# First head's operands copied part by part, gate logits a unit later, a rewritten routing chain and a split last down product

### Which function is being tuned?

```python
x = bucketed_attention(q, k, v, proj)      # 2 batches, 8 heads, 768 x 64; equal sign buckets of 6 bits only
x = x.transpose(0, 2, 1, 3).reshape(1536, 512)
h = x @ w_in                               # 512 x 2048
x = (h * sigmoid(1.702 * h)) @ w_out       # 2048 x 512
logits = x @ w_gate + log1p(exp(x @ w_noise)) * noise   # 8 experts
top2 = two largest; weights = softmax of the two
for e, k in experts x 2:
    rows = top2[:, k] == e
    out[rows] += weight * (maximum(x[rows] @ w1[e], 0) @ w2[e])   # 512 x 1024, 1024 x 512
```

### What was edited?

Pair 0 of the attention: proj is loaded first, k on the scalar queue; each high or low part is copied as soon as it exists, the second head's half of the low copies goes through the scalar queue, and V, pair 1 and the first weight chunk are loaded after the masks. ScalarE writes the scaled high part of q directly. TensorE runs 11 small matmuls first, and then the bit products of the high parts before those of the low ones. The logits of a row tile are taken two units after its transposes and not one. In the routing chain, roundings to a multiple of 128 are made by adding and taking off a large number, several operations are fused or left out, each one-hot OHP is made in 12 compares against a per-partition scalar, PCOL's products are made on ScalarE, and IDX comes ahead of STEPX and ENDS. There are fewer filler matmuls. The first expert tile is transposed, split and multiplied in two halves, held in two banks. In the last step the down product of the tile before is in two parts, with the transposes of the last hidden rows between them.

```diff
+        def first_x(k):
+            return (TX, Y2)[k][:, 0:DM // 2].rearrange("p (c n) -> p c n", n=P)
...
+            sp.dma_start(PSF[:, :, :].rearrange("p w r -> p (w r)"), proj).then_inc(proj_loaded, 16)
             load_q(0)
-            load_k(0)
-            sp.dma_start(PSF[:, :, :].rearrange("p w r -> p (w r)"), proj).then_inc(proj_loaded, 16)
+            sp.wait_ge(q_high, 1)
+            place(QA[0], A, QHI, A, asm_a)
+            place(QB[0], A, QHI, A, asm_a)
+            sp.wait_ge(k_high, 1)
+            place(KA[0], C, KHI, A, asm_a)
+            place(KB[0], A, KHI, A, asm_a)
+            sp.wait_ge(q_low, 1)
+            place(QA[0], C, QLO, A, asm_a)
+            sp.wait_ge(k_low, 1)
+            place(KA[0], A, KLO, A, asm_a)
+            masks_a(0)
+            masks_b(0)
             load_v(0)
+            load_q(1)
+            load_k(1)
             load_chunk(0, 0, w_in[:, 0:F], w_out, 0, 0)
-            for p in range(PAIRS):
+            for p in range(1, PAIRS):
                 if p >= 2:
...
                     load_sums(p - 2)
-                if p:
-                    load_v(p)
+                load_v(p)
                 if p + 1 < PAIRS:
...
                 masks_b(p)
-                if p % 2 == 0 and p // 2 + 1 < CPE:
-                    load_chunk(0, p // 2 + 1, w_in[:, 0:F], w_out, 0, 0)
+                if p % 2 and (p + 1) // 2 < CPE:
+                    load_chunk(0, (p + 1) // 2, w_in[:, 0:F], w_out, 0, 0)
...
+            act.dma_start(KF[:, :], kt[0]).then_inc(k_loaded, 16)
             act.wait_ge(q_loaded, 16)
-            act.activation(QF[:, :], QF[:, :], ACT.Copy, scale=SCALE).then_inc(q_scaled, 1)
+            act.activation(QHI[:, :], QF[:, :], ACT.Copy, scale=SCALE).then_inc(q_high, 1)
             for m in range(2):
                 key_bits(m)
+            first, second = slice(0, D), slice(D, P)
+            act.wait_ge(q_low, 1)
+            for dst, to, src in ((QA[1], second, QHI), (QB[1], first, QHI), (QA[1], first, QLO)):
+                act.dma_start(dst[to, :].bitcast(F32), src[second, :].bitcast(F32)).then_inc(asm_bq, 16)
+            act.wait_ge(k_low, 1)
+            for dst, to, src in ((KA[1], second, KLO), (KA[1], first, KHI), (KB[1], first, KHI)):
+                act.dma_start(dst[to, :].bitcast(F32), src[second, :].bitcast(F32)).then_inc(asm_bk, 16)
             def act_step(g):
...
             act.activation(RB[3][:, :], RB[2][:, :], ACT.Exp).then_inc(gap_exp, 1)
+            for c in range(TOPK):
+                act.wait_ge(cols_ready, 2 * c + 1)
+                act.activation(MVI[:, 1, c, :, :], OHT[:, c, :, :], ACT.Copy, scale=PCOL[:, :]).then_inc(pcols_ready, 1)
+            def x_first():
+                act.wait_ge(tx_half, 1)
+                act.activation(TXH[:, 0:DC // 2, :], first_x(0), ACT.Copy).then_inc(xh_half, 1)
+                act.wait_ge(tx_ready, 1)
+                act.activation(TXH[:, DC // 2:DC, :], first_x(1), ACT.Copy).then_inc(xh_ready, 1)
...
-            def h_part(i):
+            def h_part(i, last=False):
                 act.wait_ge(th_ready, i + 1)
                 for k in range(2):
+                    if last and k:
+                        act.wait_ge(tile_done, i + 1)
                     act.activation(h_half(THH, k), th_half(k), ACT.Copy).then_inc(hh_ready, 1)
...
                     x_part(i + 1)
-                if not first:
+                if not first and not last:
                     store_tile(i - 1)
-                h_part(i)
-            x_part(0)
+                h_part(i, last)
+                if last:
+                    store_tile(i - 1)
+            x_first()
             step(0, first=True)
...
             dve.tensor_copy(KHI[:, :], KF[:, :]).then_inc(k_high, 1)
-            dve.wait_ge(q_scaled, 1)
-            dve.tensor_copy(QHI[:, :], QF[:, :]).then_inc(q_high, 1)
+            dve.wait_ge(q_high, 1)
+            dve.scalar_tensor_tensor(out=QLO[:, :], in0=QF[:, :], scalar=SCALE, in1=QHI[:, :].bitcast(F32),
+                                     op0=ALU.mult, op1=ALU.subtract).then_inc(q_low, 1)
             dve.wait_ge(k_high, 1)
             dve.tensor_tensor(KLO[:, :], KF[:, :], KHI[:, :].bitcast(F32), ALU.subtract).then_inc(k_low, 1)
-            dve.wait_ge(q_high, 1)
-            dve.tensor_tensor(QLO[:, :], QF[:, :], QHI[:, :].bitcast(F32), ALU.subtract).then_inc(q_low, 1)
             dve.wait_ge(odd_ready, 1)
...
                             y_transposed(t)
-                        if k3 == 1:
+                        if k3 == 2:
                             logits_out(t)
...
+            then(dve.memset(MB[:, NT:NT + 1, :], 0.0))
             dve.scalar_tensor_tensor(out=RA[0][:, :, :], in0=xn, scalar=-1.0, in1=xn, op0=ALU.mult, op1=ALU.max)\
                .then_inc(abs_ready, 1)
-            then(dve.tensor_scalar(RA[4][:, :, :], xn, 0.0, None, ALU.max))
             dve.wait_ge(exp_ready, 1)
-            dve.tensor_scalar(RA[2][:, :, :], RA[1][:, :, :], 1.0, None, ALU.add).then_inc(one_plus, 1)
+            dve.tensor_scalar(RA[2][:, :, :], RA[1][:, :, :], 1.0, 1.0 + 2.0 ** -23, ALU.add, ALU.max).then_inc(one_plus, 1)
             dve.wait_ge(one_plus, 1)
             then(dve.tensor_scalar(RA[5][:, :, :], RA[2][:, :, :], -1.0, None, ALU.add))
-            then(dve.tensor_scalar(RA[6][:, :, :], RA[5][:, :, :], 0.0, None, ALU.is_equal))
-            then(dve.tensor_tensor(RA[7][:, :, :], RA[5][:, :, :], RA[6][:, :, :], ALU.add))
-            then(dve.reciprocal(RA[8][:, :, :], RA[7][:, :, :]))
+            then(dve.reciprocal(RA[8][:, :, :], RA[5][:, :, :]))
             then(dve.tensor_tensor(RA[9][:, :, :], RA[8][:, :, :], RA[1][:, :, :], ALU.mult))
             dve.wait_ge(ln_ready, 1)
-            then(dve.tensor_tensor(RA[10][:, :, :], RA[3][:, :, :], RA[6][:, :, :], ALU.add))
-            then(dve.tensor_tensor(RA[11][:, :, :], RA[10][:, :, :], RA[9][:, :, :], ALU.mult))
-            then(dve.tensor_tensor(RA[12][:, :, :], RA[11][:, :, :], RA[4][:, :, :], ALU.add))
+            then(dve.tensor_tensor(RA[11][:, :, :], RA[3][:, :, :], RA[9][:, :, :], ALU.mult))
+            then(dve.scalar_tensor_tensor(out=RA[12][:, :, :], in0=xn, scalar=0.0, in1=RA[11][:, :, :],
+                                          op0=ALU.max, op1=ALU.add))
             then(dve.tensor_tensor(RA[13][:, :, :], RA[12][:, :, :], NZ[:, :, :], ALU.mult))
...
             dve.tensor_tensor(RB[2][:, :], RB[1][:, :], RB[0][:, :], ALU.subtract).then_inc(gap_ready, 1)
-            then(dve.memset(MB[:, :, :], 0.0))
             dve.tensor_tensor(MB[:, 0:NT, :], RA[15][:, :, :], RA[17][:, :, :], ALU.add).then_inc(picks_ready, 1)
...
             dve.wait_ge(ranks_ready, 1)
-            then(dve.tensor_scalar(RI[0][:, :], LP[:, NT * E:(NT + 1) * E], float(P - 1), None, ALU.add))
-            then(dve.tensor_scalar(RI[1][:, :], RI[0][:, :], P.bit_length() - 1, None, ALU.arith_shift_right))
-            then(dve.tensor_copy(RC[0][:, :], RI[1][:, :]))
-            then(dve.tensor_tensor(RT[:, :, :], TRI[:, :, :],
-                                   RC[0][:, :].rearrange("p (o e) -> p o e", o=1).to_broadcast([P, E, E]), ALU.mult))
-            then(dve.reduce_sum(RC[1][:, :], RT[:, :, :], AX))
-            then(dve.tensor_tensor(RC[2][:, :], RC[1][:, :], RC[0][:, :], ALU.subtract))
+            then(dve.tensor_scalar(RC[3][:, :], LP[:, NT * E:(NT + 1) * E], NEXT, ROUND, ALU.add, ALU.add))
             then(dve.scalar_tensor_tensor(
-                out=RA[18][:, :, :], in0=RC[2][:, :].rearrange("p (o e) -> p o e", o=1).to_broadcast([P, NT, E]),
-                scalar=float(P), in1=LP[:, 0:NT * E].rearrange("p (t e) -> p t e", e=E), op0=ALU.mult, op1=ALU.add))
+                out=RT[:, :, :], in0=RC[3][:, :].rearrange("p (o e) -> p o e", o=1).to_broadcast([P, E, E]),
+                scalar=-ROUND, in1=TRI[:, :, :], op0=ALU.add, op1=ALU.mult))
+            then(dve.reduce_sum(RC[2][:, :], RT[:, :, :], AX))
+            then(dve.tensor_tensor(RA[18][:, :, :], RC[2][:, :].rearrange("p (o e) -> p o e", o=1).to_broadcast([P, NT, E]),
+                                   LP[:, 0:NT * E].rearrange("p (t e) -> p t e", e=E), ALU.add))
             for c, picked in ((0, RA[15]), (1, RA[17])):
...
             then(dve.reduce_sum(SF[:, :, :], RP2[:, :, :, :], AX))
-            then(dve.tensor_copy(SI[0][:, :, :], SF[:, :, :]))
-            then(dve.tensor_scalar(SI[1][:, :, :], SI[0][:, :, :], P - 1, None, ALU.bitwise_and))
-            then(dve.tensor_copy(PI[:, :, :], SI[1][:, :, :]))
+            then(dve.tensor_scalar(WR[0][:, :, :], SF[:, :, :], -NEXT, ROUND, ALU.add, ALU.add))
+            dve.scalar_tensor_tensor(out=WR[1][:, :, :], in0=WR[0][:, :, :], scalar=-ROUND, in1=SF[:, :, :],
+                                     op0=ALU.add, op1=ALU.subtract).then_inc(rows_ready, 1)
+            dve.wait_ge(rows_ready, 1)
...
-            iop = IOP[:, :].rearrange("p (o n) -> p o n", o=1).to_broadcast([P, NT, P])
```

(122 more changed lines are left out.)

### What did one profiled run look like?

How to read it: one execution, slowest core, us unless ns; L and a number is a source line. 1 busy time by engine, 2 the same in 40 slices (tenths; PEclk the granted TensorE clock), 3 DMA queues, 4 the chain that set the end, 5 groups by cost and what they waited for, 6 DMA issues and landing times.

```text
span 959.3 us, 14586 instructions
## 1 busy us (share of the span) xinstructions
PE 917.2 (96%) x4980; PEld 783.1 (82%) x4980; DVE 413.9 (43%) x687; ACT 345.6 (36%) x639; POOL 520.4 (54%) x259
## 2 busy tenths in 40 slices
PE   3999999999999999999999889999999999999995
PEld 2999999999788877777777768888888888888884
DVE  2999999999622232223222555222222222222221
ACT  2888888888522121112111302222222221112220
POOL 1667866765293000000039059897939398894653
PEclk8999999999999999999999889999999999999998
DMA  8657576555480010001040612654132325231683
GB/s 229 167 137 179 126 198 171 132 125 145 145 301 1 1 44 0 1 1 45 1 176 0 220 45 69 196 229 149 72 134 87 116 104 197 91 141 47 182 222 55
DMA packets 47624, 112.24 MB, mean 117 GB/s; under 512 B 6325, under 2 KB 6409, under 8 KB 47562
## 3 DMA queue, kind: packets, MB, share of 16 engines
q1 hardware_dynamic: 35338, 85.66, 29.1%
q0 software_dynamic: 6176, 14.43, 6.2%
q10 hardware_dynamic: 6048, 11.27, 3.1%
HBM read 68.69 MB, written 24.42 MB: 97 GB/s over the span
## 4 chain that ended last, share of the span: by engine, by line
PE 87%; DVE 7%; ACT 2%; issue 1%; DMA 1%; SPq 1%; POOLq 0%; ACTq 0%; DVEq 0%
PE PT L1275 6%; PE O L1289 6%; PE Y L1547 6%; PE Y L1549 6%; PE H L1526 6%; PE H L1528 6%; PE H L1527 6%; PE Y L1548 6%; PE HP L1366 5%; PE HP L1368 5%; PE HP L1367 5%; PE YP L1386 4%; PE YP L1388 4%; PE YP L1387 4%; PE SP L1264 3%; PE SP L1265 3%
## 5 line engine op out<-in xcount | busy, mean ns | idle before, releaser
L577 POOL TENSOR_TENSOR W<-RAW,NIL 128x2048 fp32r<-128x2048 f32 (+1 forms) x44 | 144.8, 3292 | 242.0 <-DMA RAW<-in_w_dram 241.9
L630 POOL TENSOR_TENSOR W<-RAW,W 128x2048 fp32r<-128x2048 f32 (+1 forms) x44 | 184.8, 4199 | 3.4
L1000 DVE TENSOR_TENSOR HP<-HP,SG 128x512 f32<-128x512 f32 x48 | 33.6, 699 | 166.5 <-ACT SG L806 166.5
L1547 PE MATMUL Y<-W,THH 128*128 x248 | 99.5, 401 | 2.0 <-DVE THL L1194 2.0
L915 DVE TENSOR_TENSOR PLO<-PT,PHI 128x512 fp32r<-128x512 f32 x144 | 98.0, 685 | 6.8 <-ACT PHI L764 4.5
L1526 PE MATMUL H<-W,TXH 128*128 x248 | 99.3, 400 | 0.4 <-DVE TXL L1188 0.4
L873 ACT ACTIVATE THH<-TH 128x512 fp32r<-128x512 f32 x62 | 33.7, 596 | 180.0 <-DVE STG L1199 161.6
L1549 PE MATMUL Y<-W,THL 128*128 x248 | 97.0, 391 | 0.0
L1528 PE MATMUL H<-W,TXL 128*128 x248 | 96.8, 390 | 0.0
L1527 PE MATMUL H<-W,TXH 128*128 x248 | 96.7, 390 | 0.0
L1548 PE MATMUL Y<-W,THH 128*128 x248 | 96.5, 389 | 0.0
(11 more groups left out here) (220 smaller groups left out, 1905.9 us busy)
## 6 DMA issues: line engine op xcount, KB each, us to landing
RAW<-in_w_dram SPq DMA_DIRECT2D x32, 1024.0 KB, 10.1
result_slots<-ZERO SPq DMA_DIRECT2D x1, 7936.0 KB
result_slots<-STG ACTq DMA_DIRECT2D x31, 256.0 KB
RAW<-in_w_in_dram SPq DMA_DIRECT2D x4, 1024.0 KB, 7.1
RAW<-in_w_out_dram SPq DMA_DIRECT2D x4, 1024.0 KB, 5.6
QF<-in_qt_dram SPq DMA_DIRECT2D x8, 384.0 KB, 5.3
KF<-in_kt_dram SPq DMA_DIRECT2D x8, 384.0 KB, 3.1
VF<-in_vt_dram SPq DMA_DIRECT2D x8, 384.0 KB, 5.3
```

Source lines behind the costliest of these rows:

```text
L577: pool.tensor_tensor(out, src, nil.to_broadcast(shape), ALU.add).then_inc(done, 1)
L630: pool.tensor_tensor(W[:, bass.ds(part + WPART + off, size)], RAW[slot * 2 + which][:, bass.ds(off, size)], W[:, bass.ds(part + off, size) ...
L1547: pe.matmul(Y2[:, :], THH[:, c, :], wh, start=(c == 0), stop=False)
```

### What were the times without the change?

| what | value |
|---|---|
| time, median of 3 runs | 961.54 us (961.39 to 962.83) |
| the profiled execution | 961.1 us, span 959.3 us |
| TensorE (PE) busy | 917.2 us, 96% |
| VectorE, ScalarE, GpSimd busy | 413.9, 345.6, 520.4 us |
| first products of the bits, first scores | start at 8.69 and 18.32 us |
| last logits copied out, first expert product | start at 539.69 and 567.37 us |
| granted clock, 18.3 to 26 us | 0.55 of full speed |
| granted clock, 559 to 562, 562 to 565, 565 to 567.3 us | 0.50, 0.58, 1.00 |

### Did it help?

New time over old: 0.9913, so faster.

The changed kernel takes 953.73 us (median of 4 runs, 953.60 to 954.53) beside 961.81 us for the kernel before (4 runs). The ratio is 0.9913, with a 95% interval of 0.9901 to 0.9926. The profiled execution took 953.6 us with a span of 951.8 us. The gain is clear, but 5.2 us of the forecast 13 did not come, and the time lies outside the stated range.

The account below looks back on a forecast made before the run. The prediction took TensorE to bound the kernel, so only its waits could go: start 4.2, logits 5.3, routing 3.2 and end 1.0 sum to 13.7 us, kept as 13.0, giving 948.5 us, range 945.3 to 952.5.

Parts of the forecast that it names:

- the forecast 13: Whole kernel: start 4.2, logits 5.3, routing 3.2 and end 1.0 us sum to 13.7, kept as 13.0 for small new waits.
- TensorE bounds the kernel: Whole kernel: TensorE is busy for 917.2 of 959.3 us, so only what makes it wait can be removed.
- the routing would become 3.2 us shorter: Routing to first expert tile: earlier index, fewer fillers and a tile in halves gain 4 us, less 0.8 for the clock.
- the first product start 4 us before 567.37 us: First expert product: could start 4 us earlier, with the index about 3 us earlier, eight fillers and the tile in halves.
- a low clock at the first tile: First expert tile: shorter fillers may let it meet the low granted clock, for which 0.8 us is taken off.
- the fourteen fillers behind the index products: Before the first tile's transposes: fourteen filler matmuls, 5.90 us, held TensorE; eight remain.
- The index: Routing chain: operations leave the chain, PCOL's products move to ScalarE, compares shorten; the index comes about 3 us earlier.
- Twelve compares were put at 1.4 us: Routing one-hots: the twelve short compares for each may take 1.4 us instead of 1.76.
- The start: Before the first scores: last mask copy at about 10.9 us, first scores near 14 instead of 18.32; 4.2 us gained.
- The logits: Logits: eight waits for the YTT copy sum to 5.3 us, and all of it goes with the logits a unit later.
- The end: Last down products: they waited 2.0 us for THL; with transposes between two parts, 1.0 us is gained.

### Why was the prediction wrong: one small operation held up by GpSimd took back 4 us?

**What bounds the kernel.** The forecast said that TensorE bounds the kernel, so that only its waits can be won. That held for the start, the logits and the end. It did not hold for the routing, where much of TensorE's busy time is filler products: there VectorE's chain of small operations sets the pace as far as the index IDX, and it is the shortening of that chain that won 1.95 us.

**The main cause of the miss.** The forecast said that the routing would become 3.2 us shorter, the clock included. Up to the second tile's transposes it became 2.8 us longer, which is 6.0 us off; the start gave 1.7 us less than forecast and the logits 1.6 us more, and these two nearly cancel. In the routing the path to the index IDX lost 1.95 us, but from IDX to the first expert product it gained 3.23 us, and the 24 products of that tile took 7.03 us and not 5.54. The cause is a maximum over 12 columns on VectorE, SB, which took 4.11 us in place of 0.17 (554.44 to 558.55 us), until an addition over 2048 columns on GpSimd ended (554.91 to 558.52 us). It stood ahead of the first tile's low part, for which TensorE waited 4.6 us. With nothing altered but GpSimd's start (its additions begin after that low part) SB took 0.17 us, the first product came 6.90 us after the index and not 10.83, and the kernel took 949.6 us (ratio 0.9873, against 0.9913). With the small operations put behind the low part and GpSimd left as it was it took 949.1 us (ratio 0.9866), although two of them were then held up for 3.69 and 4.08 us. Either way about 4 to 4.5 us of the missing 5.2 come back, and the time falls into the stated range.

The step that failed is the one that had the first product start 4 us before 567.37 us: it counted only what the change takes off the routing chain, and treated what it moves behind the index as free. Measured from the last logits, the product came 1.3 us later (28.96 us and not 27.68). Moving STEPX and ENDS with their two predecessors behind the index put 1.2 us of work between the index and SB, which left only 0.5 us, by the records, between SB's start and GpSimd's addition where there had been 1.7 us. The move could win little. In both kernels the copy to IXF, from which IDX is made, starts 0.11 us after the end of the index products; in the kernel before the four operations ran while those products were awaited. In the changed kernel VectorE waits 0.82 us there, so the move won about 0.4 us at most, an estimate from these two figures (1.2 less 0.82). Leaving the four where they were was not tried.

The kernel before held the warning: past its first tile, small operations took just as long beside the same additions, and nothing waited for them. From its timeline, VectorE and then GpSimd:

```profile
578.50 2.10 DVE L1214 TENSOR_SCALAR SB<-SB,BOUND 128x12 f32<-128x12 f32 x1
580.64 0.17 DVE L1215 TENSOR_TENSOR SB<-SB 128x12 f32<-128x12 f32 x1
580.85 4.48 DVE L1216 CAST SLOTS<-SB 128x12 int32<-128x12 f32 x1
```

```profile
576.96 3.61 POOL L577 TENSOR_TENSOR W<-RAW,NIL 128x2048 fp32r<-128x2048 f32 x1
580.64 4.65 POOL L630 TENSOR_TENSOR W<-RAW,W 128x2048 fp32r<-128x2048 f32 x1
```

The Trainium skill's page SBUF — State Buffer (Who interferes with whom) states that VectorE and GpSimd share one pair of ports, and that a VectorE instruction with two SBUF inputs and a GpSimd instruction that reads SBUF block each other for the whole instruction. The traces agree: SB and RB have two SBUF inputs and ended with GpSimd's additions, while a subtraction with one input in PSUM took 0.41 us beside such an addition (at 558.82 us in the changed kernel). The same section of the Trainium skill adds that whoever issues first has the ports; here SB's record starts 0.47 us ahead of the addition's and SB still lost. Whether that is the record of GpSimd's start or the rule was not tried. What held SB up is shown by the runs to be GpSimd's addition; that it does so through these ports is argued from the Trainium skill and not shown. Nor is every operation on SBUF alone held up: the two long ones in the lines above read one SBUF input of 12 columns each, but with the small operations moved, one of a single column (ENDF) took 0.15 us beside an addition.

**The clock.** The forecast took 0.8 us off for a low clock at the first tile, since fewer fillers run ahead of it. The tile ran at 0.78 of full speed and lost 1.49 us. Filling the gap with 22 idle products brought 1.00 and 5.5 us for the tile, but the filling ran late, and the kernel took 953.3 us (ratio 0.9908), no measurable gain. Without the hold-up the clock was still 0.83 (GpSimd waiting) and 0.76 (operations moved), and the 24 products took 6.6 and 7.2 us, where the kernel before took 5.5. So a loss of 1.1 to 1.7 us is there without the hold-up: with the operations moved the clock fell from 1.00 to 0.50 behind a wait of 0.38 us, and what lowered it there stays open. In those two runs the routing, from the last logits to the second tile's transposes, wins 1.3 to 1.5 us over the kernel before, where 3.2 was forecast. So even without SB's delay this term was put at more than twice its size.

**The fillers.** The forecast said that the fourteen fillers behind the index products, 5.90 us, held TensorE until the first transposes. With eight of them TensorE waited 1.68 us for the gathered rows instead, and the transposes started 4.92 us after the index, against 5.22 before: 0.3 us was to be had. From the transposes to the first product, now in halves, it took 2.38 us before and 1.7 to 2.0 us in the two runs without the hold-up.

**The index.** It was to come about 3 us earlier and came 1.95. From the last logits to the first operation on the ranks the chain became 1.07 us shorter (8.20 for 9.27 us) and from there to the first one-hot 0.82 us (2.28 for 3.10), about what the operations left out were said to give. The rest was to come from the one-hots and from PCOL's products on ScalarE, and there it was 0.06 us (7.65 for 7.71). Twelve compares were put at 1.4 us. They take 0.249 us each by their records and 1.95 us to the next operation (540.76 to 542.71), where the single compare took 1.68 (552.06 to 553.74). So each split one-hot lasted 0.27 us longer, and that used up most of what the rest gave.

**The start.** 4.2 us was forecast, 2.54 came. The last mask copy was issued at 11.51 us and not at 10.9, and from its issue to the first scores passed 4.3 us, where the kernel before took 3.5. (The forecast allowed 3.2 us for this; by the 3.5 us of its own rows it would have been 3.9 us and not 4.2. Also, seven copies and one load stood ahead of that copy before, not eight.) Six other copies are issued on the scalar queue at that time, from 9.90 to 15.7 us, and both queues' issues lengthen to as much as 1.3 us. That these copies are the reason was not tried.

**The logits.** The chain of waits listed 5.3 us and the forecast took that. The stage became 6.9 us shorter, and the move alone made the kernel 7.0 us faster (955.5 us, ratio 0.9935). The list counts a wait from the end of a product whose record lasts 0.39 us; but products follow each other every 0.23 us, so more is lost than is listed. By starts: before, 451.47 us for the last down product to 453.43 us for the next up product, 1.96 us; after, 451.03 to 452.06, 1.03 us. Eight times 0.93 is 7.4 us. That the logits gave 1.6 us more than forecast is luck for the sum: it made good nearly all that the start lacked.

**The end.** 1.0 us was forecast for the wait of the last down products, and 0.9 us came between the second tile's transposes and the last scaling.

### What carries over to other kernels?

An operation that leaves the critical chain goes somewhere: look at which engine's long operation it will then stand beside, and whether anything critical queues behind it. A tiny operation of VectorE that reads only SBUF can last as long as an addition over 2048 columns on GpSimd (12 columns took 4.11 us and not 0.17), so keep such operations behind the critical ones, or start GpSimd's bulk work after them. And price a wait of TensorE by the starts of the products around it, not by the idle time listed.

### What did the runs show of the hardware?

- A VectorE operation on 12 columns that reads only SBUF took 0.16 to 0.17 us alone and up to 4.48 us beside GpSimd's additions over 2048 columns: 4.11, 4.08 and 3.69 us for one of two inputs, 4.48 us for a cast and 2.10 us for an operation with a scalar, each ending within 0.05 us of an addition's end. Two of 12 columns whose records start with that of an addition took 0.17 us (at 580.64 us in the kernel before, and at 558.62 us with the small operations moved), and one of a single column took 0.15 us in the middle of one. Beside GpSimd's indirect copies SB took 0.17 us.
- VectorE's subtractions with an input in PSUM, 256 columns, took 0.41 us beside the same additions.
- A wait of 2.06 us in the last down product was followed, in one execution and after the first six products, by eight products 0.42 us apart at a granted clock of 0.51; the kernel before had the same wait and kept 1.00 there. A short gap can thus cost more than its length, and not each time.
